# Placing the gate transpose, the first loads and the first spreads elsewhere in an mLSTM and two dense blocks

### Which function is being tuned?

```python
for t in range(S):                      # B=2, H=8, S=768, D=40
    m_new = np.maximum(f_gate[:, :, t] + m, i_gate[:, :, t])
    f_stab = np.exp(f_gate[:, :, t] + m - m_new)
    i_stab = np.exp(i_gate[:, :, t] - m_new)
    C = f_stab * C + i_stab * outer(v_t, k_t)
    n = f_stab * n + i_stab * k_t
    y[:, :, t] = sigmoid(o_gate[:, :, t]) * (C @ q_t) / max(abs(n @ q_t), 1)
x = y as (1536, 320)
h = x @ w_in;   x = (h - tanh(h)) @ w_out             # 320 -> 2048 -> 320
h = x @ w_in2;  x = (h * tanh(softplus(h))) @ w_out2
```

### Which lines change?

The gate transpose of the next chunk moves from slot 1 of step 5 (behind input tile 5) to slot 3 (behind output tile 3). In front, GpSimd clears the padding of q behind three other clears; v and the output gate are sent behind the first gate exponentials; VectorE splits the second top before it copies the gate columns; TensorE transposes the second y before the spread of group 1 of chunk 1, and makes the spread of group 0 and the gate transpose of chunk 1 behind the first dense tile. No arithmetic is changed.

```diff
--- before.py
+++ after.py
@@ -436,13 +436,12 @@
     def _(pool):
 
         pool.memset(filler[:, :], 1.0).then_inc(filler_ready, 1)
-        pool.wait_ge(filler_ready, 1)
-        pool.memset(qs[32:ODD, :, :], 0.0).then_inc(qs_clear, 1)
-        pool.wait_ge(qs_clear, 1)
         pool.memset(ident[:, :], 0.0).then_inc(pool_link, 1)
         pool.memset(causal[:, :], 0.0).then_inc(pool_link, 1)
         pool.memset(pick[:, :].bitcast(F32), 0.0).then_inc(pool_link, 1)
         pool.wait_ge(pool_link, 3)
+        pool.memset(qs[32:ODD, :, :], 0.0).then_inc(qs_clear, 1)
+        pool.wait_ge(qs_clear, 1)
         pool.affine_select(out=ident[:, :], in_=ident[:, :], compare_op=ALU.not_equal, fill=1.0, base=0,
                            pattern=[[-1, P]], channel_multiplier=1).then_inc(c_pool, 1)
         pool.affine_select(out=causal[:, :], in_=causal[:, :], compare_op=ALU.is_ge, fill=NEG, base=0,
@@ -657,10 +656,10 @@
         for odd in range(2):
             act_.dma_start(qs[odd * ODD:odd * ODD + D, :, :],
                            q_t[bass.ds(0, 1), odd].rearrange("a d h t -> (a d) h t")).then_inc(qk_in, 16)
+        act_.sem_inc(kept, 1)
+        gate_exponentials(0)
         act_.dma_start(v1[:, :, :], v_tok[bass.ds(0, 1)].rearrange("a t h d -> (a t) h d")).then_inc(v_in, 16)
         act_.dma_start(og[:, :, :], o_tok[bass.ds(0, 1)].rearrange("a t h d -> (a t) h d")).then_inc(og_in, 16)
-        act_.sem_inc(kept, 1)
-        gate_exponentials(0)
         weights_from_rows(0, 1)
         weights_of(0, 0)
         weights_from_rows(0, 2)
@@ -955,8 +954,8 @@
         weigh_scores(0, 0)
         weigh_scores(0, 1)
         dve.wait_ge(a_turned, 2)
+        split_top(1)
         gate_columns(0, True)
-        split_top(1)
         weigh_scores(0, 2, acc)
         weigh_scores(0, 3, acc)
         dve.tensor_copy(cols[:, 0:NH], inter[:, 2 * P:2 * P + NH]).then_inc(a_cols, 1)
@@ -1319,6 +1318,9 @@
 
 
             if first and (k, slot) == (0, 0):
+                mask_rows(1, 0)
+                spread_rows(1, 0)
+                turn_gates(1, True)
                 pe.wait_ge(x_ready, 2)
                 for q in (2, 3):
                     mask_rows(1, q)
@@ -1342,7 +1344,7 @@
                 sum_chunk(c, 1, 1, False, first)
                 sum_state(c, 0)
                 sum_state(c, 1)
-            if (k, slot) == (5, 1):
+            if (k, slot) == (5, 3):
                 if n is not None:
                     turn_gates(n)
             if (k, slot) == (7, 0):
@@ -1435,14 +1437,11 @@
         turn_first_y(0)
         for b in range(NB):
             sum_state(0, b)
+        keep_dense(1)
+        turn_first_y(1)
         pe.wait_ge(top_split, 2)
         mask_rows(1, 1)
         spread_rows(1, 1)
-        keep_dense(1)
-        turn_first_y(1)
-        mask_rows(1, 0)
-        spread_rows(1, 0)
-        turn_gates(1, True)
         steps(0, 1, 2, True)
         with pe.Fori(1, G - 2) as g:
             steps(g, g + 1, g + 2)
```

### What did one profiled run look like?

How to read it: one execution, slowest core, us unless ns; L and a number is a source line. 1 busy time by engine, 2 the same in 40 slices (tenths; PEclk the granted TensorE clock), 3 DMA queues, 4 the chain that set the end, 5 groups by cost and what they waited for, 6 DMA issues and landing times.

```text
span 415.6 us, 10077 instructions
## 1 busy us (share of the span) xinstructions
PE 408.1 (98%) x3883; PEld 386.2 (93%) x3883; DVE 259.1 (62%) x534; ACT 278.1 (67%) x481; POOL 163.9 (39%) x130
## 2 busy tenths in 40 slices
PE   8999999999999999999999999999999999999997
PEld 4789999999999999999999999999989989998896
DVE  6878877586677758646266667766564564455460
ACT  4897657246525624632366698988779778887991
POOL 4469604222321422232159037540551353155243
PEclk9999999999999999999999999999999999999999
DMA  6994610450161038200323210000000000010001
GB/s 222 293 298 122 146 68 3 112 155 0 51 148 63 0 106 246 62 3 2 92 78 111 76 52 2 0 33 2 0 33 1 2 0 0 2 64 2 1 2 63
DMA packets 15827, 28.21 MB, mean 68 GB/s; under 512 B 2544, under 2 KB 8432, under 8 KB 15792
## 3 DMA queue, kind: packets, MB, share of 16 engines
q1 hardware_dynamic: 15404, 26.74, 21.9%
q10 hardware_dynamic: 388, 0.99, 0.8%
HBM read 25.73 MB, written 2.00 MB: 67 GB/s over the span
## 4 chain that ended last, share of the span: by engine, by line
PE 85%; DVE 5%; ACT 4%; issue 3%; POOL 2%; POOLq 0%; ACTq 0%; DVEq 0%
PE bank L1241 39%; PE bank L1249 27%; PE bank L1494 10%; PE bank L1169 2%; PE bank L1184 2%; PE bank L1200 2%; POOL act_lo L508 1%; PE bank L1216 1%; DVE decay L853 1%; PE bank L1470 1%; DVE bank L874 1%; DVE y L880 1%; ACT soft L711 1%; DVE bank L866 1%; DVE mixed L863 0%
## 5 line engine op out<-in xcount | busy, mean ns | idle before, releaser
L508 POOL TENSOR_TENSOR act_lo<-hid,act_hi 128x512 fp32r<-128x512 f32 x48 | 65.9, 1406 | 96.5 <-ACT act_hi L726 96.5
L1241 PE MATMUL bank<-x_lo,wi_hi 128*128 128x256 f32 x330 | 88.6, 283 | 0.0
L1249 PE MATMUL bank<-wo_hi,act_hi 128*128 128x320 f32 x256 | 79.9, 312 | 0.3 <-DVE act_lo L231 0.3
L1249 PE MATMUL bank<-wo_hi,act_lo 128*128 128x320 f32 x256 | 79.1, 309 | 0.0
L1249 PE MATMUL bank<-wo_lo,act_hi 128*128 128x320 f32 x256 | 79.1, 309 | 0.0
L231 POOL TENSOR_TENSOR act_lo<-act,act_hi 128x512 fp32r<-128x512 f32 x28 | 36.2, 1294 | 104.8 <-ACT act_hi L574 104.8
L1241 PE MATMUL bank<-x_hi,wi_hi 128*128 128x256 f32 x220 | 64.3, 292 | 0.2 <-POOL wi_lo L301 0.2
L1241 PEld LDWEIGHTS bank<-x_lo,wi_hi 128*128 128x128 f32 x330 | 63.1, 191 | 0.0
L1241 PE MATMUL bank<-x_hi,wi_lo 128*128 128x256 f32 x220 | 62.2, 283 | 0.0
L919 DVE TENSOR_TENSOR act<-bank,act 128x512 f32<-128x512 f32 x48 | 33.1, 690 | 46.6 <-ACT act L568 46.1
L568 ACT ACTIVATE act<-bank 128x512 f32<-128x512 f32 x48 | 28.6, 600 | 43.9 <-PE bank L1241 43.7
(11 more groups left out here) (154 smaller groups left out, 935.3 us busy)
## 6 DMA issues: line engine op xcount, KB each, us to landing
stage<-w_out SPq DMA_DIRECT2D x8, 640.0 KB, 5.2
decay<-neg_top_rows SPq DMA_DIRECT2D x8, 512.0 KB, 3.7
stage<-w_in SPq DMA_DIRECT2D x6, 512.0 KB, 6.0
ks<-k_t SPq DMA_DIRECT2D x12, 160.0 KB
kt<-k_tok SPq DMA_DIRECT2D x6, 320.0 KB, 7.0
out<-out_sb SPq DMA_DIRECT2D x12, 160.0 KB, 1.9
v<-v_tok SPq DMA_DIRECT2D x5, 328.0 KB, 6.2
qs<-q_t SPq DMA_DIRECT2D x10, 160.0 KB
```

The costliest lines, as they stand in the source:

```text
L508: pool.tensor_tensor(act2_lo[:, half, p, :], hid[:, p, :], act2_hi[:, half, p, :], ALU.subtract).then_inc(low2, 1)
L1241: last = pe.matmul(dst, w, x, start=(n == 0), stop=(n == len(parts) - 1))
L1249: last = pe.matmul(dst[b][:, 0:DM], a[:, t], w[:, j, :], start=(first and n == 0), stop=(last_tile and n == 2))
```

### How long did it take before?

| what | value |
| --- | --- |
| median of 3 runs | 416.74 us (416.59 to 417.44) |
| the profiled execution | 417.42 us, its span 415.6 us |
| TensorE, VectorE, ScalarE, GpSimd busy | 98%, 62%, 67%, 39% |
| the chain that ended last, by engine | PE 85%, DVE 5%, ACT 4%, issue 3%, POOL 2% |
| the chain, costliest lines | L1241 39%, L1249 27%, L1494 10% |
| q lands, first scores start (L1169) | at 7.60 us, after 0.45 us of waiting |
| loads of v and the output gate in front, issued | at 2.96 and 3.36 us |
| first touch of v (L463) | at 8.36 us |
| sigmoid of chunk 0 on ScalarE (L537) | 13.73 to 14.56 us |
| second y of chunk 0 (L880, DVE) | 16.26 to 16.75 us |

### What was predicted before the run?

Behind the first 28 us TensorE, 98% busy over the span, was taken as almost all of the chain. From 416.74 us, 1.2 us for the transpose and 0.8 us for the front gave 414.7 us, range 413.8 to 415.9.

### Did it help?

Faster: a run takes 0.7% less time than it did.

The changed kernel takes 414.31 us, median of 9 runs (413.61 to 421.33); the kernel before, in the same runs, 417.12 us (416.59 to 424.24). The ratio is 0.993 with a 95% interval of 0.9903 to 0.9957, a gain of 2.8 us by the medians of all nine. The forecast was 414.7 us, in 413.8 to 415.9. Some executions of every kernel here, before too, take 5 to 8 us longer because TensorE works at a slower pace through the front: the ratio leaves them out (medians of the others 416.9 and 414.3 us, a gain of 2.6), and of a profile that fell into one only the part behind the front is used. A span, from the first to the last instruction, is 1.8 us shorter than the time of the same execution.

What follows compares the result with a forecast made beforehand.

Steps and rivals of the forecast that it cites:

- the sum of 2.0 us: Whole kernel: 1.2 us from the gate transpose plus 0.8 us from the front, taken off 416.74 us.
- The term of the transpose: TensorE behind the first 28 us: moving the next chunk's gate transpose removes its four waits for y, 1.2 us.
- The term of the front: Before the first output tile: the earlier first dense tile brings 0.8 us to the end.
- its reader: Behind the moved transpose: the copy of the columns stands behind residue 6, which needs a later input tile anyway.
- The first dense tile at 18.1 us in place of 18.93: End of the front: second y's transposes come earlier, but ScalarE's half weight split (0.84 us) still precedes the second x_hi.
- the top's split: VectorE in front: splitting the second top takes 1.38 us beside GpSimd's kw; it should go ahead of the gate columns.
- the product: Front multiplication: starts at 12.24 though the last weights were ready at 11.57; should start about 0.5 us earlier.
- the sigmoid as the cap: ScalarE in front: the output gate's sigmoid limits the gain from the earlier multiplication to 0.45 us.
- the second y's transposes: TensorE in front: y ready at 16.75, transposes start at 17.44; moved ahead of mask, spread and filler, about 16.65.
- q and the later loads: Front loads: q sent some 0.4 us later but no longer sharing transfers, counted nothing; v and gate have about 3 us spare.
- the front's gain reaches the end whole: From first dense tile to end: 0.8 us carried through; 0.9 us of spread and gate transposes fit before first output tile.
- The slower rival: Front: later loads queue behind first weights, sigmoid some 3 us late, ending near 418.3 us; chance of slower 0.05.

### Why was the prediction right?

The main cause of the gain is the move of the gate transpose by two slots. With that line alone the kernel had a ratio of 0.9948 to the one before (the whole change 0.993), spans of 413.0 to 413.3 us where it was 415.5: 2.2 us of the 2.6 to 2.8 us. The rest, 0.4 to 0.6 us, is what is left of an earlier front; it is small beside the intervals of the two ratios (0.9931 to 0.9964 and 0.9903 to 0.9957), which overlap. The profiles show 0.8 us of it at the second output tile.

That the sum of 2.0 us came so close is partly luck. The term of the transpose was 1.0 us too small. The term of the front, 0.8 us, is met in the changed kernel's profile by two things that the forecast hadn't counted: q landed some 1.1 us earlier than before in that execution, and a collision of VectorE with GpSimd took 1.2 us back.

**The transpose, forecast at 1.2 us: right in mechanism, little over half in size.** The forecast took the idle time that the waits show, 1.3 us in four. The price was 0.46 us in each of the three groups behind the first, where the waits show 0.20 to 0.22: from the last matmul ahead to the second behind, the starts lay 0.84 us apart and now 0.38. The matmul ahead of a wait runs out its 0.28 us, where in the stream the next one starts 0.12 us behind it, and the idle column doesn't hold that. In the group with the 0.70 us wait, the run with this line alone won about 0.9 us (32.06 us from the first output tile to the scores of chunk 2, before 32.92). 3 x 0.45 + 0.86 = 2.2 us. That its reader wouldn't suffer was right: the steps between chunks got shorter by the whole amount.

**The first dense tile at 18.1 us in place of 18.93: right, for an execution in which q lands as late as before.** With q landing for a start of the scores at 7.73 us (before 7.60), the front as changed started the tile at 18.09 us. Each step that the forecast named is in the rows: the top's split 0.28 us in place of 1.38, the product 0.03 us behind the last weights, the sigmoid as the cap (0.25 us of wait), the second y's transposes without a wait behind y. The changed kernel's own profile shows 16.91 us because q landed earlier in it, 1.2 us earlier than in that execution (6.49 against 7.68 us) and some 1.1 earlier than before (first scores at 6.54 against 7.60). Of the two causes TensorE's order is shown: from the start of the first y to that of the first dense tile it took 4.24 us before (14.69 to 18.93) and 3.67 with TensorE's order and the gate transpose changed alone (14.58 to 18.25), the same 3.67 as with all moves. VectorE's order isn't: without it, the split of the top still at 1.39 us, that kernel's first y started 6.76 us behind the first scores, where it was 7.09 before and is 6.70 with all moves.

**q and the later loads, counted as nothing: not contradicted.** The same beginning of the program had q's transfer take 3.54 us in one execution and 4.74 in another. With v and the output gate sent directly behind q again, the scores started at 7.13 us without a wait. So the later sending isn't shown to bring q forward, and v and the gate weren't late either: GpSimd first touched v at 9.14 us, kw still started at 10.76 (before 10.81).

**That the front's gain reaches the end whole: this step failed, and took back what the early q had given.** The forecast counted 0.8 us at the first dense tile and carried it to the end, with only the first output tile checked on the way. The first output tile came 2.0 us earlier, the second only 0.8. VectorE's scans of the next gates had lain in a gap of GpSimd's work (29.27 to 30.19 us). The earlier front moved them by 2.0 us, but GpSimd's kw (keys times weights) waited 0.94 us for its keys by DMA, so the gap moved by less. The first scan met kw and took 0.92 us in place of 0.40, and the scan of the maxima then fell behind the start of GpSimd's weight split and took 1.70 us in place of 0.47. The two output tiles lay 7.88 us apart in place of 6.67.

The eight profiles bear this out. In the three in which a scan met GpSimd, kw had waited 0.94, 1.02 and 1.54 us for its keys, and the tiles lay 7.88, 9.61 and 9.78 us apart. In the five with free scans, before among them, kw had waited 0.40 us or not at all, and the step was 6.66 or 6.67 us. That the late keys are the root is read from this and from the rows; no run moved their load alone. With ScalarE's high part taken ahead of its weight splits, so that GpSimd's split starts later, the step was 6.66 us, but the keys were there in time in that execution, so it doesn't show a remedy.

The page "SBUF — State Buffer" of the Trainium skill, section "Who interferes with whom", states that "A DVE instruction with two SBUF inputs contends with a GpSimd instruction that reads SBUF", that the shared ports are an exclusive lock, and that the order of issue decides who blocks. The rows agree: a scan that began 0.29 us ahead of the split took 0.47 us, one that began 0.11 us behind took 1.70, and products with one operand in PSUM took 1.27 us for two beside a GpSimd split, as they did without one.

**The slower rival, the sigmoid delayed by the later loads, didn't occur.** (The terms that it names, 1.2 us won and some 3 us lost, give 418.5 us, not 418.3.) The danger in the front was another: with the transpose's move and TensorE's front order alone, the scan met GpSimd in all its steps in the profiled execution, TensorE stood idle for 2.78 us, its granted clock fell to 0.50, and the span was 418.3 us. Three executions of that kernel with a clock of 1.00 ended at 413.5 to 414.2 us.

What stays open: how much each of the front's four moves brings. With TensorE's front order put back the spans were 414.0 to 414.4 us, more of a loss than the whole front is worth by the other comparison, and the profile doesn't show the reason.

### What carries over to other kernels?

A short wait of a busy TensorE costs more than its idle time: compare the starts of the matmuls on both sides with those of a place without a wait, here 0.46 us for 0.22 shown, and 0.9 for 0.70. Before a stage is pulled forward, list what VectorE and GpSimd run side by side there with operands in SBUF; small instructions of VectorE that sit in a gap of GpSimd's work are lost when the gap doesn't move along, as where it hangs on a DMA. And judge a front that begins with loads by more than one execution: the landing of q alone moved it by 1.2 us.

### What did the runs show of the hardware that was not expected?

- A VectorE instruction on 16 partitions of one element, 0.15 us when alone, took 1.32 to 1.62 us beside GpSimd's weight split, and scans of 0.40 and 0.47 us took up to 1.52 and 1.70 us. The profile shows this as a longer instruction, not as a wait.
- After TensorE had stood idle for 2.78 us, the granted clock read 0.60 for 36 to 38 us and 0.50 for 38 to 42 us, and output matmuls started 0.27 us apart in place of 0.15. After an idle time of 3.02 us in another kernel it read 0.50 for 38 to 40 us. The page "TensorE: Matmul & The Clock Gate" of the Trainium skill, section "What's actually happening", has the array fall to 1.2 GHz after idling, with which these two agree. After an idle time of 1.05 us the mean clock of the execution stayed at 1.00.
- The six filler matmuls from 1.00 us on take 2.74 us, 0.46 each, while a filler or mask of the same size later takes 0.23 in the chain, though the granted clock of the stretch reads 1.00; the three masks behind them took 0.82 us in one execution and 1.46 in another. The profile's clock doesn't show the pace of TensorE in this front.
